# Drains of GpSimd between the token groups' scatters, and a tile-by-tile order of the last two channel tiles' product, in a fused attention, mixture-of-experts and dense kernel

### What is the reference?

```python
def _moe2_ref(x, w_in, w_out, s, b):      # x 4608 x 512, w_in 512 x 2048, w_out 2048 x 512
    h = x @ w_in
    r = np.maximum(h, 0.0)
    g = s * (r * r) + b
    return (g @ w_out).astype(np.float32)
```

### Which lines change?

GpSimd issues a drain after the scatters of each of the first 8 groups have landed and their buffers have been released. In the last group the products of the last two channel tiles (14 and 15) are ordered by token tile: for each token tile both channel tiles, six matmuls in a row, and then the signal that this tile is complete. The product as a whole waits for the low part of g of both channel tiles, where each channel tile waited for its own.

```diff
                 pool.wait_ge(out_done, 16 * GT * (g + 1))
                 pool.sem_inc(osb_free, 1)
+                if g + 1 < GROUPS:
+                    pool.drain()
...
+            def dense_down_by_tile(g, j):
+
+                pe.wait_ge(glo_done, FB * g + 2 * j + 2)
+                pe.wait_ge(conv, E * NCH + j + 1)
+                for i in range(GT):
+                    for i2 in range(2):
+                        f = 2 * j + i2
+                        rhs = [wbuf[:, WBUF + hl * PART + f * DM:WBUF + hl * PART + (f + 1) * DM] for hl in range(2)]
+                        lhs = [gT[j % 2][:, i2, hl, :] for hl in range(2)]
+                        last = split_mm(ps[:, OB + i, :], lhs, i * P, rhs, f == 0, f == FB - 1)
+                    last.then_inc(o_full, 1)
...
                 else:
-                    dense_down(g, PAIRS - 1, 0)
-                    dense_down(g, PAIRS - 1, 1)
+                    dense_down_by_tile(g, PAIRS - 1)
```

### What does the profiler show before the change?

The page is one execution under the profiler, slowest core; times in us unless marked ns, Lnnn a source line. Parts: engine busy times, 40 slices in busy tenths (PEclk is TensorE's granted clock), DMA queues, the critical chain, the costliest instruction groups (busy, mean ns, idle before and its releaser), DMA issues.

```text
span 1475.4 us, 27943 instructions
## 1 busy us (share of the span) xinstructions
PE 1404.2 (95%) x9900; PEld 1200.9 (81%) x9901; DVE 658.2 (45%) x1259; ACT 558.0 (38%) x1149; POOL 437.4 (30%) x335
## 2 busy tenths in 40 slices
PE   6888589999999999997999999999999999999996
PEld 4666468888888888886989998999999999999995
DVE  3788821111111111114574655646464554646552
ACT  5567123333333333324443333333343433333331
POOL 0146675959568877700001010000101010010101
PEclk9899689999999999999999999999999999999998
DMA  9699354535454454443766565565656556565650
GB/s 290 182 311 299 109 162 157 156 117 157 150 165 144 164 179 123 156 185 120 242 210 213 180 208 191 191 211 179 223 170 216 189 186 212 176 228 164 210 169 29
DMA packets 81808, 270.00 MB, mean 183 GB/s; under 512 B 9136, under 2 KB 23472, under 8 KB 71472
## 3 DMA queue, kind: packets, MB, share of 16 engines
q1 hardware_dynamic: 61904, 211.61, 45.0%
q0 software_dynamic: 7104, 33.60, 5.9%
q10 hardware_dynamic: 12704, 23.41, 5.3%
HBM read 222.64 MB, written 45.94 MB: 182 GB/s over the span
## 4 chain that ended last, share of the span: by engine, by line
PE 89%; DVE 4%; DMA 3%; issue 2%; ACT 1%; POOL 0%; ACTq 0%; SPq 0%; DVEq 0%; POOLq 0%
PE psum L828 19%; PE psum L830 19%; PE psum L829 19%; PE psum L914 8%; PE psum L916 8%; PE psum L915 8%; PE psum L876 2%; PE psum L663 1%; PE psum L837 1%; PE psum L905 1%; DMA weights_raw<-in_moe_w_dram 1%; DMA q_sb<-in_q_dram 1%; PE psum L765 1%; PE psum L703 1%; PE psum L724 1%
## 5 line engine op out<-in xcount | busy, mean ns | idle before, releaser
L914 PE MATMUL psum<-y_combinations,w_in_pairs 128*128 128x256 f32 x1008 | 283.5, 281 | 2.0 <-DVE r_relu L1641 1.1
L916 PE MATMUL psum<-y_combinations,w_in_pairs 128*128 128x256 f32 x1008 | 283.1, 281 | 0.0
L915 PE MATMUL psum<-y_combinations,w_in_pairs 128*128 128x256 f32 x1008 | 282.9, 281 | 0.0
L638 POOL DMA_INDIRECT out_dram<-weights_raw,out_row_of_y x36 | 34.6, 961 | 803.2 <-ACT weights_raw L1245 795.0
L828 PE MATMUL psum<-weights_split,gT 128*128 128x512 f32 x576 | 229.2, 398 | 0.0
L829 PE MATMUL psum<-weights_split,gT 128*128 128x512 f32 x576 | 226.2, 393 | 0.0
L830 PE MATMUL psum<-weights_split,gT 128*128 128x512 f32 x576 | 225.8, 392 | 0.0
L914 PEld LDWEIGHTS psum<-y_combinations,w_in_pairs 128*128 128x128 f32 x1008 | 190.8, 189 | 8.4 <-issue 1.3
L915 PEld LDWEIGHTS psum<-y_combinations,w_in_pairs 128*128 128x128 f32 x1008 | 190.9, 189 | 5.8
L916 PEld LDWEIGHTS psum<-y_combinations,w_in_pairs 128*128 128x128 f32 x1008 | 190.9, 189 | 0.0
L1496 DVE TENSOR_TENSOR hT_lo<-psum,hT_hi 128x512 fp32r<-128x512 f32 x78 | 50.3, 686 | 258.7 <-ACT hT_hi L1118 257.5
(11 more groups left out here) (230 smaller groups left out, 2158.7 us busy)
## 6 DMA issues: line engine op xcount, KB each, us to landing
w_in_pairs<-w_in_combinations SPq DMA_DIRECT2D x72, 1280.0 KB, 6.0
w_in_pairs<-w_in_combinations SPq DMA_DIRECT2D x72, 512.0 KB, 4.2
weights_raw<-in_moe_w_dram SPq DMA_DIRECT2D x64, 512.0 KB, 4.1
w_in_combinations<-w_in_combinations_sb POOLq DMA_DIRECT2D x8, 1792.0 KB, 6.9
y_sorted<-y_slot ACTq DMA_DIRECT2D x39, 256.5 KB, 3.6
x_slot<-x_by_expert ACTq DMA_DIRECT2D x38, 257.0 KB, 2.8
k_sb<-in_k_dram SPq DMA_DIRECT2D x16, 576.0 KB, 6.6
q_sb<-in_q_dram SPq DMA_DIRECT2D x16, 576.0 KB, 8.2
```

The source lines that it names most:

```text
L638: nc.gpsimd.indirect_dma_start(out, bass.IndirectOffsetOnAxis(ap=out_row[:, t:t + 1], axis=0), osb(i), None).then_inc(out_done, 16)
L914: nc.tensor.matmul(dst, ring[:, slot, a_, 0, k_, :], ops[:, 0, b_, k_, :], start=opens, stop=False, skip_group_check=not first_)
L915: nc.tensor.matmul(dst, ring[:, slot, a_, 0, k_, :], ops[:, 1, b_, k_, :], start=False, stop=False, skip_group_check=not first_)
L916: done_ = nc.tensor.matmul(dst, ring[:, slot, a_, 1, k_, :], ops[:, 0, b_, k_, :], start=False, stop=closes, skip_group_check=not first_)
```

### How fast was the old version?

| | us |
|---|---|
| time, median of 3 | 1480.29 (1479.6 to 1483.66) |
| profiled execution, its own time | 1477.04 |
| profiled execution, span of the trace | 1475.4 |
| TensorE busy | 1404.2 (95%) |
| VectorE busy | 658.2 (45%) |
| ScalarE busy | 558.0 (38%) |
| GpSimd busy | 437.4 (30%) |

### What was predicted before the run?

TensorE was taken to bound the dense stage, with the change acting only on the last 20 us. Sum: 1480.3 - 0.9 (tile order) - 3.4 (drains) = 1476.0 us, range 1471.5 to 1480.3; chances: faster 0.45, same 0.51, slower 0.04.

### What happened to the run time?

The edit saved 0.71% of the run time.

| | before | after |
|---|---|---|
| median of 6 runs each | 1483.18 us (1479.6 to 1485.0) | 1470.13 us (1464.89 to 1475.35) |
| ratio, 95% interval | | 0.9929 (0.9906 to 0.9953) |
| profiled execution, its own time | 1477.04 | 1466.22 |
| span of the trace | 1475.4 | 1464.5 |
| TensorE busy | 1404.2 | 1405.3 |

The kernel became faster by 0.7% (0.5 to 0.9%). The ratio and its interval are estimated over all runs; the quotient of the two medians is 0.9912, inside the interval. TensorE's busy time grew by 1.1 us; what shrank is time in which no engine is counted as busy.

The account below looks back on a forecast made before the run.

Parts of the forecast that it names:

- The last group's tile order: End of the last group: first scatter 1.4 us earlier, the last tile then binding, last scatter at 1463.85 not 1464.76; saves about 0.9 us.
- The eight drains delay nothing: GpSimd between groups: the drains stand in its pauses of 73 to 81 us, behind the buffers' release, and cost no time.
- The tail behind the last bytes: The 8.2 us without shown work at the end: if largely GpSimd clearing up behind 84 transfers, drains save 2 to 6 us.
- The fixed-cost rival: End of the span: the tail is a fixed cost, only 0.9 us is saved, time 1479.4 us; no separate chance, "same" 0.51.
- The slower side: Drains make later scatters or the last clean-up dearer, say 0.6 us in each of 8 groups, about 1484 us; chance 0.04.

### Why was the prediction right in direction and too small in size?

The main cause of the gain is that GpSimd no longer has to clear up behind the whole kernel's software-made transfers after the last byte has landed. The kernel before leaves 92 such transfers to the drain that closes its program, and that drain takes 7.58 us; the changed kernel leaves 4, and it takes 0.36 us. The drain stands behind the last bytes, where nothing hides it, so the stretch from the last scatter's issue to the end of the span fell from 9.7 to 2.4 us. With the drains alone that stretch was 2.47 us and the kernel took 0.9962 (0.9937 to 0.9986) of the time before; with the tile order alone the stretch was 9.66 us and the ratio 0.9998 (0.9976 to 1.002).

- *The last group's tile order saves about 0.9 us.* Right. The product was forecast to start about 0.8 us later and to end 0.8 us later, and the last scatter to move from 0.30 us behind its predecessor to 0.27 us behind the last tile's copy. The step from group 7's last scatter to group 8's last is 77.17 us before, 76.25 us after and 76.24 us with the tile order alone. The chain did pass from the first tile to the last: the last scatter is now released by VectorE's copy. The first scatter moved by 1.25 us, where 1.4 us was forecast.
- *The eight drains delay nothing, as they stand in pauses of 73 to 81 us.* Right, though the shortest pause was 72.43 us before the change and 71.18 us after it. The first eight groups take 604.38 us from first to last scatter without drains and 604.37 us with them. A single drain is not free: with nothing to clear up it cost 0.55 us on the path, and the first of the eight has the work of 60 transfers to do and takes 4.97 us, but all of it falls where GpSimd would have waited for the next group.
- *The tail behind the last bytes is GpSimd clearing up behind all software-made transfers, and the drains take 3.4 us of it (2 to 6 us).* The mechanism was right, and this is the term that was mis-sized: it measured 7.22 us, the closing drain's 7583 ns less 364 ns. The prediction hedged between a backlog and a fixed cost, and took the likeliest case from the middle of the two. But of the 8.3 us of silence 7.58 us were the drain; the other 0.7 us or so is as long in the changed kernel. The trace of the kernel before already held that drain, starting at 1467.6 us, under the line at which the program is closed; what the eight drains would take off it, it could not show. The prediction also counted 84 transfers and left out the 8 writes of the combined w_in operands that GpSimd issues as plain transfers. The price is 0.082 us for each: a drain took 7.58 us with 92 transfers since the one before, 2.98 us with 36, 0.36 us with 4 and 0.05 us with none.
- *The fixed-cost rival (1479.4 us).* It is excluded by one drain with 88 transfers behind it, moved between a tile's copy and its scatter: the pause there grew from 0.27 to 8.01 us, 7.26 us of it the drain, while the tail fell to 2.45 us.
- *The slower side (drains that cost 0.6 us in each of eight groups, 1484 us).* An empty drain does cost 0.55 us, near to that figure; it did not become time, since no drain of the change is on the path: the eight take 7.5 us together, all in GpSimd's pauses.
- *The sum.* Forecast were 4.3 us less; the terms that were measured in the traces give 0.92 + 7.22 = 8.1 us less, 0.55%, inside the interval of the timed ratio (0.5 to 0.9%). The range of 1471.5 to 1480.3 us was wider than its terms: with 6 us, the most that was granted to the drains, the sum comes to 1473.4 us, and nothing was said for the 1.9 us below. 1480.29 us less 8.1 us would be 1472.2 us, outside the terms and inside the range only through that margin. The median of 1470.13 us lies 1.4 us below the range.

What the timed ratio holds beyond 8.1 us (its centre is 10.5 us) was not traced to the change. The start of the first output scatter, far ahead of the drains and of the new order, lies anywhere between 780.5 and 786.9 us in eight traces, and the changed kernel's is the earliest. The last scatter of the attention stage's rows already starts at 189.8 us in the kernel before, 190.6 us in the changed one and 195.6 us in the one with the drain on the path, so part of the spread among the kernels arises in that stage. Of the 10.8 us between the two profiled executions, 2.7 us lie ahead of the first output scatter, which starts at 783.2 us before and at 780.5 us after; these do not arise in the attention stage, at whose last scatter the changed kernel is 0.8 us late. Why the starts spread was not tried.

### What carries over to other kernels?

Look at what lies between the last byte moved and the end of the span. Where no engine shows work there, ask the trace for the line at which the program is closed: the silence can be GpSimd's closing drain, which clears up behind the indirect and plain transfers that GpSimd issued and grows with their number, here 0.082 us each. Put a drain of GpSimd behind transfers that have landed, in a pause of GpSimd that is long enough for it (0.55 us and 0.082 us for each transfer here), and leave only the last few to the end. Fewer, larger transfers should do the same by this price; no run here tried it. When the end of a kernel is a chain of equal steps on one engine, make the first step's input early, but count what that does to the last one: here 1.25 us at the first scatter were worth 0.92 us at the end.

### What did the runs show of the hardware?

- A drain on GpSimd has a length that is linear in the number of transfers that GpSimd has issued since the drain before. The records are 0.05 us with none, 0.36 to 0.37 us with 4, 2.98 us with 36, 4.64 us with 56, 4.97 us with 60, 7.26 us with 88 and 7.58 us with 92; 0.046 us and 0.082 us for each transfer meet all of them within 0.02 us. It goes so where all the transfers have landed. Plain transfers of 1792 KB count as indirect ones do: were the 8 plain ones free, the 92 would be 84 at 0.090 us each, against 0.082 us for 36 scatters alone. Scatters of 64 rows in place of 128 left the drain behind 36 of them at the same 2982 ns. Drains behind transfers that had not yet landed were not tried.
- On the path a drain costs about 0.5 us more than its record: 0.82 us from copy to scatter around a record of 0.05 us, 8.01 us around one of 7.26 us, and 0.27 us without a drain.
- The Trainium skill, in "VectorE: DVE Perf Modes", section "The DRAIN you can't avoid", says of the drains that the runtime puts into the preamble and postamble on all five engines that they take a constant 12 ns or so. No row shown here is one of those. Their figure must not be carried over to the drain that closes this kernel's own program (line 67): on GpSimd it took from 0.36 to 7.58 us, with the number of transfers left to it.
- The Trainium skill, in "Perfetto Trace Analysis", section "DMA Instruction — SWDGE (GPSIMD)", says that the profiler's end of such a DMA is the moment at which the last descriptor has been generated and not that at which the data has moved. The traces agree that the record ends before the data have moved: an output scatter's issue shows 0.96 us, its landing comes 2.7 us after the issue at the least. What ends the record they do not show.
